# Two-stage gated network on folded attention: six token pairs instead of seven, with another order of the groups

### Which function is being tuned?

```python
qn = q / (norm(q, axis=1, keepdims=True) + 1e-06)
kn = k / (norm(k, axis=1, keepdims=True) + 1e-06)
s = kn.transpose(0, 2, 1) @ qn / tau          # 256 x 256
a = exp(s - s.max(-1, keepdims=True)); a /= a.sum(-1, keepdims=True) + 1e-09
x = (v @ a).reshape(6016, 256)
h = x @ moe_w_in                              # 256 -> 2048
y = maximum(0.01 * h, h) @ moe_w_out          # 2048 -> 256
gate = 1 / (1 + exp(-(y @ moe2_w_gate)))      # 256 -> 1536
out = (gate * (y @ moe2_w_val)) @ moe2_w_out  # 1536 -> 256
```

### Which lines change?

The tokens are split into five pairs of 2 x 512 and one of 2 x 448. All eight `h` groups of a pair stand together: none runs between `y` and the gate any more, and `h` group 0 of the next pair is split around the last output terms. `y` runs one group behind `h` instead of two, except for groups 6 and 7, whose terms are in `y_last` in another order; the `h` blocks have two places instead of three. The next pair's `v` is loaded into the place of its own low halves during gate and value, and its sums and halves are made there by VectorE and ScalarE in gate/value groups 1 to 4, instead of at the end of `h`. GpSimd makes the low halves of two of the seven `y` inputs. In the front, the halves of `w_in` and of the first `v` are made in another order, between the W copies and the first `h` group. The last output goes out in four transfers, one per bank. Line numbers in the profile are those of the kernel before.

```diff
-PAIRS = 7
-HALF_MAX = 432
+PAIRS = 6
+HALF_MAX = 512
-G_SLOTS = 3
+G_SLOTS = 2
...
-    ORDER = [("h", 0, 0), ("h", 0, 1)]
+    ORDER = []
     for p in range(PAIRS):
-        ORDER += [("h", p, k) for k in range(2, HG)]
-        if p < LAST:
-            ORDER += [("h", p + 1, 0)]
+        ORDER += [("h", p, k) for k in range(HG)]
         for j in range(GG):
             ORDER += [("gate", p, j), ("value", p, j)]
-        if p < LAST:
-            ORDER += [("h", p + 1, 1)]
     X = {group: x for x, group in enumerate(ORDER)}
...
-        if kind == "value":
-            place = [n for n in range(G_SLOTS) if p == LAST or n != G_SLOT["h", p + 1, 0]][k % 2]
-        elif p == 0 and k < G_SLOTS:
-            place = k
-        elif k == 0:
-            place = G_SLOT["h", p - 1, HG - 3]
-        elif k <= 2:
-            place = G_SLOT["value", p - 1, GG - 3 + k]
-        else:
-            place = G_SLOT["h", p, k - 3]
+        place = k % G_SLOTS
...
+        v_raw, y_raw = (at(n, [7, HALF_MAX], F32, x + 4 * 7 * HALF_MAX) for n, x in (("v_raw", vx_at), ("y_raw", yx_at)))
...
+        Y_HI, Y_DVE, Y_POOL = (0, 3, 1, 2, 6, 4, 5), (0, 1, 2, 6, 4), (3, 5)
...
             def load_v(p):
                 if p > 0:
-                    sp.wait_ge(v_split, 7 * p)
-                if p > 1:
-                    sp.wait_ge(out_stored, 16 * (p - 1))
+                    sp.wait_ge(product_mm, 7 * (X["h", p - 1, HG - 1] + 1))
                 n = HALVES[p]
-                sp.dma_start(second[:, 0:4 * n].rearrange("p (c n) -> p c n", c=CB), columns(v, p)).then_inc(v_in, 16)
+                for c in range(CB):
+                    sp.dma_start(v_raw[:, 4 * c:4 * c + 3:2, 0:n],
+                                 columns(v, p)[:, c].rearrange("p (j n) -> p j n", j=2)).then_inc(v_in, 16)
...
-                if kind == "h" and k == 7 and p < LAST:
+                if kind == "gate" and k == 1 and p < LAST:
                     load_v(p + 1)
...
+            def y_lo(p, m):
...
+                nc.gpsimd.tensor_tensor(yx[:, 1, m, 0:n], y_source(p, m), yx[:, 0, m, 0:n].bitcast(F32),
+                                        ALU.subtract).then_inc(y_split_pool, 1)
...
+            for p in range(PAIRS):
+                for m in Y_POOL:
+                    y_lo(p, m)
...
-            for n in range(EARLY):
-                split_w_in(n)
...
+            v_hi_(0, 0)
...
+            v_hi_(0, 1)
             for d in range(CB):
                 act.wait_ge(eT_mm, d + 1)
...
-            for n in range(IN_EARLY, IN_EARLY + 2):
-                split_w_in(n)
-            for m in range(4):
-                v_hi_(0, m)
-            for n in range(IN_EARLY + 2, len(IN_PIECES)):
-                split_w_in(n)
+            split_w_in(2)
+            split_w_in(3)
             act.wait_ge(att_step, E_SCALE)
             W_copy(0)
+            split_w_in(4)
+            split_w_in(5)
             W_copy(1)
+            v_hi_(0, 2)
+            W_copy(2)
+            slot_hi_(("h", 0, 0))
+            v_hi_(0, 3)
+            split_w_in(6)
+            W_copy(3)
+            split_w_in(7)
+            W_copy(4)
+            s1_copy(("h", 0, 0))
             for m in range(4, 7):
                 v_hi_(0, m)
-            W_copy(2)
-            slot_hi_(("h", 0, 0))
-            W_copy(3)
-            W_copy(4)
             W_copy(5)
             slot_hi_(("h", 0, 1))
...
-                if p < LAST:
-                    for m in range(7):
-                        v_hi_(p + 1, m)
                 y_hi_(p, 0)
                 y12_copy(p)
-                for m in range(1, 5):
+                for m in Y_HI[1:6]:
                     y_hi_(p, m)
-                if p < LAST:
-                    s1_copy(("h", p + 1, 0))
+                s1_copy(("gate", p, 0))
                 y_hi_(p, 5)
-                y_hi_(p, 6)
-                if p < LAST:
-                    for b in range(4):
-                        g_evict(("h", p + 1, 0), b)
...
+                    if p < LAST and j > 0:
+                        for m in ((), (), (0, 1), (2, 3), (4, 5, 6), ())[j]:
+                            v_hi_(p + 1, m)
                 if p < LAST:
-                    ahead = ("h", p + 1, 1)
-                    s1_copy(ahead)
-                    p_hi(("value", p, GG - 1), 2)
-                    g_evict(ahead, 0)
-                    p_hi(("value", p, GG - 1), 3)
-                    for b in range(1, 4):
-                        g_evict(ahead, b)
-                else:
-                    p_hi(("value", p, GG - 1), 2)
-                    p_hi(("value", p, GG - 1), 3)
+                    s1_copy(("h", p + 1, 0))
+                p_hi(("value", p, GG - 1), 2)
+                p_hi(("value", p, GG - 1), 3)
+                if p < LAST:
+                    g_evict(("h", p + 1, 0), 0)
                 out_copy(p, 0)
                 out_copy(p, 2)
+                if p < LAST:
+                    for b in range(1, 4):
+                        g_evict(("h", p + 1, 0), b)
...
-                    if p < LAST and k >= HG - 2:
-                        for which in (0, 1) if k == HG - 2 else (2, 3):
-                            v_sums_(p + 1, which)
...
-                if p < LAST:
-                    for m in range(7):
-                        v_lo(p + 1, m)
                 y_lo(p, 0)
                 y_sums_(p, 0)
                 y_sums_(p, 1)
                 y_sums_(p, 2)
-                for m in range(1, 5):
-                    y_lo(p, m)
+                y_lo(p, 1)
+                y_lo(p, 2)
+                y_lo(p, 6)
                 y_sums_(p, 3)
-                if p < LAST:
-                    first_sums(("h", p + 1, 0))
-                y_lo(p, 5)
-                y_lo(p, 6)
-                if p < LAST:
-                    last_sums(("h", p + 1, 0))
+                y_lo(p, 4)
...
+                    if p < LAST and j > 0:
+                        for which in range(4 if j == 1 else 0):
+                            v_sums_(p + 1, which)
+                        for m in ((), (), (0, 1), (2, 3), (4, 5, 6), ())[j]:
+                            v_lo(p + 1, m)
                 before = ("value", p, GG - 1)
-                if p < LAST:
-                    ahead = ("h", p + 1, 1)
-                    first_sums(ahead)
                 p_mult(before, 3)
                 p_lo(before, 2)
                 p_lo(before, 3)
+                ahead = ("h", p + 1, 0)
+                if p < LAST:
+                    first_sums(ahead)
+                    g_lo(ahead, 0)
+                out_copy(p, 1)
+                out_copy(p, 3)
                 if p < LAST:
                     last_sums(ahead)
-                    for b in range(4):
+                    for b in range(1, 4):
                         g_lo(ahead, b)
-                out_copy(p, 1)
-                out_copy(p, 3)
...
+                terms = [((0, 0), early, 1), ((0, 0), early, 2), ((0, 0), late, 1), ((0, 1), early, 0),
+                         ((0, 0), late, 2), ((0, 1), early, 3), ((0, 1), late, 0), ((0, 1), late, 3)]
+                for bank in Y_BANKS[2:]:
+                    terms += [(bank, k, b) for k in (early, late) for b in ((1, 2), (0, 3))[bank[1]]]
+                for (c, j), k, b in terms:
+                    pe.wait_ge(g_split, 4 * (HG * p + k) + b + 1)
+                    ending = (k, b) == (late, 2 + j)
+                    mm = y_term(("h", p, k), b, c, False, ending)
+                    if ending:
+                        mm.then_inc(y_bank, 1)
...
             for p in range(PAIRS):
-                for k in range(2, HG):
+                for k in range(2 if p == 0 else 1, HG):
                     group_first(("h", p, k))
-                    y_blocks(p, k - 2, (0, 1))
+                    if k < HG - 1:
+                        y_block(p, k - 1, 0)
+                        y_block(p, k - 1, 1)
+                    else:
+                        y_block(p, k - 2, 2)
+                        y_block(p, k - 2, 3)
                     group_last(("h", p, k))
-                    y_blocks(p, k - 2, (2, 3))
+                    if k < HG - 2:
+                        y_block(p, k - 1, 2)
+                        y_block(p, k - 1, 3)
                 y_last(p)
-                if p < LAST:
-                    group_first(("h", p + 1, 0))
-                    group_last(("h", p + 1, 0))
...
                 if p < LAST:
-                    group_first(("h", p + 1, 1))
-                    group_last(("h", p + 1, 1))
+                    group_first(("h", p + 1, 0))
                 o_last(p)
+                if p < LAST:
+                    group_last(("h", p + 1, 0))
```

More of the change, by code:

```diff
@@ L138, in build @@
         vx = put("vx", [2, 7, HALF_MAX], F32R)
-        prep_at = top[0]
-        prep = put("prep", [3, HALF_MAX])
         sums_at = top[0]
-        s1, u2, u3 = (put(n, [HALF_MAX]) for n in ("s1", "u2", "u3"))
```

(187 more changed lines are left out.)

181 lines of the change are left out of this document (90 added, 91 removed).

### Where does the old version spend its time?

One profiled execution on the slowest core, in us unless ns is written; L12 is line 12 of the kernel. 1 busy time (PEld: TensorE's weight loads), 2 busy tenths in 40 slices (PEclk: granted clock), 3 DMA queues, 4 the chain that ended last, 5 costly groups with the idle time before them and its releaser, 6 DMA issues.

```text
span 1156.2 us, 15648 instructions
## 1 busy us (share of the span) xinstructions
PE 1117.4 (97%) x5644; PEld 1044.1 (90%) x5644; DVE 866.1 (75%) x1484; ACT 590.1 (51%) x1143; POOL 108.3 (9%) x137
## 2 busy tenths in 40 slices
PE   9989989999999999999999999999999999999997
PEld 8878878899889999899998999989999989999897
DVE  6878879975777857777667877678775777865876
ACT  8866664545643455534555435564454544444442
POOL 6560134200000000100001000010000010000000
PEclk9989999999999999999999999999999999999999
DMA  9534615453244432343433343414444143432330
GB/s 332 208 133 167 237 60 179 164 212 127 82 146 155 159 126 96 128 149 138 157 115 109 132 156 128 154 67 160 142 150 151 64 160 130 158 127 96 128 128 30
DMA packets 31933, 163.02 MB, mean 141 GB/s; under 512 B 3440, under 2 KB 3440, under 8 KB 31856
## 3 DMA queue, kind: packets, MB, share of 16 engines
q1 hardware_dynamic: 31856, 162.02, 40.2%
HBM read 137.50 MB, written 24.51 MB: 140 GB/s over the span
## 4 chain that ended last, share of the span: by engine, by line
PE 79%; DVE 8%; ACT 6%; issue 2%; POOL 1%; DVEq 0%; ACTq 0%
PE ps L1006 27%; PE ps L1008 26%; PE ps L1007 26%; ACT gp L560 2%; DVE u L808 1%; DVE u L802 1%; ACT ring L622 1%; ACT second L568 1%; DVE ring L876 1%; DVE second L814 1%; ACT s L528 1%; ACT blocks L568 1%; DVE blocks L814 1%; DVE second L853 1%; ACT blocks L580 0%
## 5 line engine op out<-in xcount | busy, mean ns | idle before, releaser
L1006 PE MATMUL ps<-yx,ring 128*128 128x432 f32 (+1 forms) x588 | 215.7, 367 | 19.0 <-ACT second L568 6.7
L1007 PE MATMUL ps<-yx,ring 128*128 128x432 f32 (+1 forms) x588 | 211.2, 359 | 0.0
L1008 PE MATMUL ps<-yx,ring 128*128 128x432 f32 (+1 forms) x588 | 210.5, 358 | 0.0
L841 DVE TENSOR_TENSOR gp<-blocks,gp 128x432 fp32r<-128x432 f32 (+1 forms) x200 | 119.6, 607 | 63.9 <-ACT blocks L568 63.1
L587 ACT ACTIVATE gp<-second 128x432 fp32r<-128x432 f32 (+1 forms) x168 | 93.0, 561 | 142.2 <-DVE second L853 142.1
L802 DVE TENSOR_TENSOR u<-ps,s 128x432 f32<-128x432 f32 (+1 forms) x140 | 84.5, 604 | 106.2 <-PE ps L1008 78.6
L1006 PE MATMUL ps<-gp,wo_hi 128*128 128x432 f32 (+1 forms) x448 | 160.5, 358 | 1.1 <-DVE gp L841 1.1
L1008 PE MATMUL ps<-gp,wo_hi 128*128 128x432 f32 (+1 forms) x448 | 159.9, 357 | 0.0
L1007 PE MATMUL ps<-gp,wo_lo 128*128 128x432 f32 (+1 forms) x448 | 159.7, 356 | 0.0
L1006 PE MATMUL ps<-vx,ring 128*128 128x432 f32 (+1 forms) x392 | 144.5, 369 | 8.0 <-DVE u L808 3.5
L560 ACT ACTIVATE gp<-blocks 128x432 fp32r<-128x432 f32 (+1 forms) x150 | 83.7, 558 | 129.3 <-DVE blocks L814 107.6
(11 more groups left out here) (121 smaller groups left out, 1870.1 us busy)
## 6 DMA issues: line engine op xcount, KB each, us to landing
ring<-weight_slots SPq DMA_DIRECT2D x120, 896.0 KB, 4.5
weight_slots<-ring SPq DMA_DIRECT2D x20, 896.0 KB, 4.4
kq<-in_kq_dram SPq DMA_DIRECT2D x23, 512.0 KB, 5.4
second<-in_v_dram SPq DMA_DIRECT2D x6, 864.0 KB, 6.2
out_dram<-second SPq DMA_DIRECT2D x6, 864.0 KB, 3.5
piece<-in_w_out_dram SPq DMA_DIRECT2D x14, 256.0 KB, 3.2
raw<-in_w_gv_dram SPq DMA_DIRECT2D x12, 256.0 KB, 4.5
w_in_raw<-in_w_in_dram SPq DMA_DIRECT2D x2, 1024.0 KB, 10.7
```

The source lines that it names most:

```text
L841: nc.vector.tensor_tensor(g_block(group, b, 1), block_tile(group, b), g_block(group, b, 0).bitcast(F32), ALU.subtract).then_inc(g_split, 1)
L1006: nc.tensor.matmul(acc, w_h, x_h, start=start, stop=False, skip_group_check=more)
L1007: nc.tensor.matmul(acc, w_l, x_h, start=False, stop=False, skip_group_check=more)
L1008: return nc.tensor.matmul(acc, w_h, x_l, start=False, stop=stop, skip_group_check=more)
```

### How fast was the old version?

| | before |
|---|---|
| median of 3 runs | 1157.58 us (1157.01 to 1159.04) |
| the profiled execution's own time | 1158.03 us |
| its span in the trace | 1156.2 us |
| TensorE matmul (PE) busy | 1117.4 us, 97% |
| TensorE weight load (PEld) busy | 1044.1 us, 90% |
| VectorE (DVE) busy | 866.1 us, 75% |
| ScalarE (ACT) busy | 590.1 us, 51% |
| GpSimd (POOL) busy | 108.3 us, 9% |
| mean granted TensorE clock | 0.996 |

### What was predicted before the run?

The prediction took TensorE to bound the kernel almost everywhere. It summed -24 (streaming) - 4 (one pair less) + 7.5 (turns) - 1 (front) = -21.5 us, giving 1136 us, range 1126 to 1148.

### Faster or slower?

New time over old: 0.9707, so faster.

The kernel takes 1123.64 us (1123.46 to 1124.38, 4 runs) against 1157.47 us: a ratio of 0.9707, 95% interval 0.969 to 0.9723, 33.8 us less. The forecast was 1136 us, range 1126 to 1148: the direction was right, the size too small.

A forecast was written before the change was run, and what follows sets the result against it.

The forecast's parts named there:

- The streaming term: All TensorE matmuls: wider halves mean 756 fewer, each with a share not growing with columns; 1036.3 to 1012.5 us, 24 saved.
- The turns: From h to gate: no h group stands between y and gate, so 1.5 us more on each of five turns, 7.5 us.
- one pair less: Turns between pairs: they cost some 3.7 us per pair, so dropping one pair saves about 4 us.
- The work on v in gate and value: VectorE takes eleven operations of the next v there, about 0.69 us each; counted within the turns' 7.5 us.
- Front: Start of the kernel, TensorE idle for 5 of 30 us at clock 0.89: reordering it gains 1 us.

### Why it came out faster by more than forecast

**The main cause.** The size of the halves brings 31 of the 34 us, in two halves of about 15.5 us, and the new order of the work only 3.1 us. With the new order but seven pairs of 432 columns the kernel took 1154.6 us instead of 1157.7. With six pairs of 512 columns whose rows lie 2080 bytes apart in SBUF it took 1139.1 us. With the same six pairs at 2048 bytes, which is the change, it took 1123.6 us. The new sizes in the old order were not run, so this split holds for the new order.

- The first 15.5 us, from seven pairs to six, are stalls: time above the plain distance of matmul starts fell from 54.8 us to 38.0. There is one pair less, with its 4.2 us of stalls, and in each later pair they fell from 4.2 to 3.2 us. In the first pair, where VectorE and ScalarE also split the weights, they fell from 27.9 to 20.2 us. Two reasons fit, and neither was tried by itself: the work on the weights does not grow with the tokens and has a longer pair to hide in, and VectorE's operations grow less than the columns (the sum that makes `u2` went from 604 to 676 ns, 12% more for 17% more columns).
- The second 15.5 us are streaming: 512-column matmuls started 0.2272 us apart at a pitch of 2048 bytes and 0.2326 us at 2080, 1015.8 against 1035.5 us in all; some 5 us of the 20 are given back as stalls (38.0 to 42.9 us).

**The streaming term: near in size, wrong in what it was read from.** The prediction compared 432 columns (0.1967 us) with 512 (0.2273 us), read from the two that each matmul carries a share that does not grow with columns (31 ns by these two), and counted 24 us for 756 matmuls less. Measured are 21.2 us. But the two widths also differed in their place in memory, and the runs fall into two groups by it.

- With rows 1728, 2016 or 2080 bytes apart, full pairs of 432, 504 and 512 columns cost 0.453 to 0.455 ns per column. The count of matmuls does not show there: in the new order seven pairs of 432, six of 504 and six of 512 all stream in 1033.7 to 1035.5 us.
- With rows 1536 or 2048 bytes apart, 320, 384 and 512 columns start 0.1467, 0.1738 and 0.2272 us apart: some 0.42 ns per column and 13 ns beside it, an estimate from these three. There the count does show: eight pairs of 384 columns stream 17.3 us longer than six of 512.

Not everything fits: at 2048 bytes 448 columns (the last pair of the change) start 0.2044 us apart and 504 columns 0.2269 us, both above that estimate. The prediction's step went from the first group to the second, so its gain holds the place of the rows too: with the matmuls of the change, the other pitch alone streams 19.7 us longer. The sum came out near because the end point was itself a measured row. Seven pairs of 432 columns in rows 2048 bytes apart were not run, so how the 21.2 us divide between count and place is open.

**The turns: the step that failed.** The prediction put 1.5 us more on each of five turns from h to gate (7.5 us), since no h group stands between y and gate any more, and took 4 us off for one pair less: 3.5 us of loss. Measured, all stalls together fell by 6.9 us. The first gate products of two pairs in a row, in the kernel before and then in the changed one:

```profile
468.96 0.44 PE L1006 MATMUL ps<-yx,ring 128*128 128x432 f32 x1 [1.12 <-ACT second L568]
...
621.65 0.44 PE L1006 MATMUL ps<-yx,ring 128*128 128x432 f32 x1 [1.12 <-ACT second L568]
```

```profile
515.15 0.39 PE L1037 MATMUL ps<-yx,ring 128*128 128x512 f32 x1
...
690.81 0.39 PE L1037 MATMUL ps<-yx,ring 128*128 128x512 f32 x1
```

A steady pair of the kernel before takes 152.7 us from one to the next, 4.1 us above 756 plain starts; one of the changed kernel takes 175.4 to 175.7 us, 3.6 to 3.9 us above. With the new order but the old seven pairs of 432 columns it takes 152.6 us in the mean, 4.4 us above. So a pair with the new turn, the work on v included, loses 0.3 us and not 1.5. The rest of the fall comes with the six longer pairs, as told above, where the prediction had 4 us. The 1.12 us wait at the first gate product of the kernel before was read as a wait for y. Its releaser was ScalarE's write of `second`, which there is the eviction of the h group ahead (ended at 621.51 us, the product starts at 621.65): the group that was meant to cover the turn had put its own evictions on ScalarE in front of the gate. In the changed kernel the first gate product starts 0.22 us after the last y term, a plain distance. That the work on y is spread over three engines is part of it: with GpSimd's two halves put back on VectorE the kernel took 3.7 us more.

**The work on v in gate and value: counted inside those 7.5 us, as a delay of every turn.** Without it (its loads too) the kernel took 1113.3 us, so it costs 10.3 us in all, but in another place: 6.2 us lie in gate and value of the first pair and 0.5 to 1.0 us in each of the next four. That 10.3 is near 7.5 is luck. What the same work cost at the end of h, where the kernel before had it, was not run. It is cheap only because it just fits: eleven more VectorE operations per pair cost 44.8 us, more than their own 38.3. TensorE's waits for VectorE's sums there grew from 7.2 to 35.8 us, and the mean granted clock fell from 0.998 to 0.985.

**Front and tail: undersized.** One us was counted for the front, from the stretch of 60 to 90 us where TensorE was idle for 5 us; measured are 4.6 us before the first matmul on v. In the kernel before TensorE waited there 1.7 us for the first weight slot (`ring`) and 1.4 us for `eT_lo`, both from VectorE; neither wait is in the trace of the changed kernel.

```profile
PE ps L1006 <- DVE ring L876: 1.7, 1, 1.7
...
PE ps L1006 <- DVE eT_lo L917: 1.4, 1, 1.4
```

In the first pair itself the gain and a new loss nearly cancel: stalls up to its first gate product fell from 14.3 to 9.6 us, and those of its gate and value rose from 9.4 to 13.3 us.

The tail was not counted; storing the last output bank by bank goes with 1.6 us less behind the last matmul (not tried by itself).

**The sum.** Forecast -21.5 us, measured -34.3 us of span: 10.4 us from the stalls, 3.6 from the front, 1.6 from the tail, and 2.8 back from streaming.

**Beside the Trainium skill.** The Trainium skill, page "TensorE: Matmul & The Clock Gate", section "Back-to-back issue gap", gives columns / 2.4 GHz + 2.5 ns as the gap of an isolated matmul at the full clock, by which 512 columns would be 215.8 ns apart (an estimate from that page), and about 131 ns per matmul of 512 columns for a stream of weight loads and matmuls. No run here reaches either: the measured 227.2 and 232.6 ns decide. The Trainium skill, page "SBUF — State Buffer", section "Operand start alignment", asks only that an operand begin at a multiple of its element size and says that this is about legality, not speed. The pitch of 2080 bytes keeps that rule, and costs 5.4 ns per matmul here.

### What carries over to other kernels?

Measure the distance of matmul starts at the very width and SBUF pitch that you plan, and vary one at a time: two widths taken from different buffers do not give a fixed share. Before a wait is charged to the work you mean to expose, follow its releaser to the tile: a group placed as cover can be what the engine waits for. When work moves into a stage, ask how far the engine there is from full: here the work on the next v costs 10 us, and as many VectorE operations again cost 45.

### What did the runs show of the hardware that was not expected?

- 512 float32 columns cost 0.2272 us per matmul with rows 2048 bytes apart and 0.2326 us with rows 2080 bytes apart, on the same work. 504 columns cost 0.2269 us at 2048 bytes and 0.2285 us at 2016.
- The spread tells the two groups apart as well. Of the plain distances, 90% or more lie on two neighbouring ns with rows 2048 bytes apart (226 and 227 ns, for 504 and for 512 columns) and with rows 1536 bytes apart (173 and 174 ns for 384 columns, 146 and 147 ns for 320). With rows 1728, 2016 or 2080 bytes apart the middle 80% spread over 7 to 9 ns in the full pairs. The last pairs at 2048 bytes are no such case: 448 columns spread from 200 to 207 ns, 488 columns from 221 to 242.
- Why is open. The start of the row that is read does not decide by itself: row 0 of v's high halves begins at the same place with either pitch, the first two matmuls of an h group both read it, and they start 0.2268 us apart at 2048 bytes and 0.2324 us at 2080. The tiles behind v moved in that run, those of VectorE and ScalarE too.
- The weight load (0.188 us) was no floor for the distance of two starts: 320 columns started 0.1467 us apart.
- With VectorE overloaded, a TensorE wait of 3.17 us was followed by 13 starts 0.43 us apart; they lie in the stretch of 736 to 760 us, where the mean granted clock was 0.87, and have the pace of the lower of its two levels.
